# A fused attention and two-network kernel: VectorE, ScalarE and GpSimd work reordered around the second network's activation

**Trace summary.** The page is one execution under the profiler, slowest core; times in us unless marked ns, Lnnn a source line. Parts: engine busy times, 40 slices in busy tenths (PEclk is TensorE's granted clock), DMA queues, the critical chain, the costliest instruction groups (busy, mean ns, idle before and its releaser), DMA issues.

```text
span 610.4 us, 9025 instructions
## 1 busy us (share of the span) xinstructions
PE 596.9 (98%) x3322; PEld 472.9 (77%) x3322; DVE 470.6 (77%) x843; ACT 318.0 (52%) x628; POOL 253.9 (42%) x236
## 2 busy tenths in 40 slices
PE   8898999999999999999999999999999999999997
PEld 6676777777777778888887687777788888888885
DVE  5878887878665665778888678888888888877776
ACT  5856666647466543434343655444554454544442
POOL 5757777773222222266776323432222222222210
PEclk9999899999999999999999999999999999999999
DMA  8999232111111000222232100000100000100001
GB/s 301 317 360 263 73 107 55 39 39 50 49 38 42 30 1 0 63 93 84 90 104 86 35 0 1 0 2 1 63 7 1 1 0 2 69 1 1 1 0 69
DMA packets 29035, 38.72 MB, mean 63 GB/s; under 512 B 10816, under 2 KB 15424, under 8 KB 28992
## 3 DMA queue, kind: packets, MB, share of 16 engines
q1 hardware_dynamic: 28992, 38.15, 20.0%
HBM read 34.21 MB, written 3.15 MB: 61 GB/s over the span
## 4 chain that ended last, share of the span: by engine, by line
PE 77%; issue 11%; POOL 6%; DVE 4%; ACT 1%; POOLq 0%; DVEq 0%
PE ps L705 35%; PE ps L665 12%; PE ps L667 11%; PE ps L666 11%; POOL g_lo L495 3%; PE ps L642 2%; PE ps L606 2%; PE ps L624 2%; POOL wout_lo L483 1%; PE ps L731 1%; DVE arg L1022 1%; POOL win_lo L469 1%; DVE probs L983 1%; DVE arg L1024 1%; DVE probs L994 0%
## 5 line engine op out<-in xcount | busy, mean ns | idle before, releaser
L665 PE MATMUL ps<-x_hi,win_hi 128*128 128x512 f32 x384 | 154.2, 402 | 0.0
L667 PE MATMUL ps<-x_hi,win_lo 128*128 128x512 f32 x384 | 150.7, 392 | 0.0
L666 PE MATMUL ps<-x_lo,win_hi 128*128 128x512 f32 x384 | 150.0, 391 | 0.0
L495 POOL TENSOR_TENSOR g_lo<-g_raw,g_hi 128x512 fp32r<-128x512 f32 x45 | 58.3, 1295 | 183.3 <-ACT g_hi L860 179.2
L491 POOL TENSOR_TENSOR g_lo<-arg,g_hi 128x512 fp32r<-128x512 f32 x48 | 72.8, 1517 | 94.3 <-ACT g_hi L857 94.1
L919 ACT ACTIVATE arg<-arg,bias_halfpi 128x512 f32<-128x512 f32 x48 | 34.8, 724 | 115.2 <-DVE arg L1024 114.9
L665 PEld LDWEIGHTS ps<-x_hi,win_hi 128*128 128x128 f32 x384 | 72.0, 188 | 18.6 <-issue 2.3
L667 PEld LDWEIGHTS ps<-x_hi,win_lo 128*128 128x128 f32 x384 | 72.1, 188 | 16.4
L666 PEld LDWEIGHTS ps<-x_lo,win_hi 128*128 128x128 f32 x384 | 72.2, 188 | 15.2
L1082 DVE SCALAR_TENSOR_TENSOR tmp_b<-tmp_b 128x512 f32<-128x512 f32 x48 | 50.5, 1052 | 37.7 <-ACT tmp_b L936 37.7
L705 PE MATMUL ps<-wout_hi,g_hi 128*128 128x512 f32 x188 | 75.7, 402 | 2.4 <-DVE x_lo L1005 1.3
(11 more groups left out here) (93 smaller groups left out, 971.7 us busy)
## 6 DMA issues: line engine op xcount, KB each, us to landing
win_raw<-w_in_dram SPq DMA_DIRECT2D x32, 256.0 KB, 2.9
wout_raw<-w_out_dram SPq DMA_DIRECT2D x32, 256.0 KB, 3.1
k_t<-k_dram SPq DMA_DIRECT2D x8, 400.0 KB, 8.5
v_rows<-v_dram SPq DMA_DIRECT2D x4, 768.0 KB, 8.2
keys_ring<-kw_dram SPq DMA_DIRECT2D x16, 192.0 KB, 2.8
v_ring<-vw_dram SPq DMA_DIRECT2D x16, 192.0 KB
out_dram<-result SPq DMA_DIRECT2D x12, 256.0 KB, 2.2
q_ring<-q_dram SPq DMA_DIRECT2D x16, 128.0 KB, 2.7
```

The source lines that it names most:

```text
L495: nc.gpsimd.tensor_tensor(g2_lo[n % 3][:], g_raw[n % 2][:], g2_hi[n % 3][:].bitcast(F32), ALU.subtract).then_inc(g_lo_done, 1)
L665: nc.tensor.matmul(dst, win_hi[c][:, k, :], x_hi[t][k][:], start=(k == 0), stop=False)
L666: nc.tensor.matmul(dst, win_hi[c][:, k, :], x_lo[t][k][:], start=False, stop=False)
L667: last = nc.tensor.matmul(dst, win_lo[c][:, k, :], x_hi[t][k][:], start=False, stop=(k == KD - 1))
```

**Old kernel.**

- time, median of 3 runs (lowest, highest): 613.47 us (611.75, 613.59)
- the profiled execution: its own time, its span: 612.09 us, 610.4 us
- busy: TensorE matmuls, VectorE, ScalarE, GpSimd: 596.9, 470.6, 318.0, 253.9 us
- TensorE busy in 340 to 350 us, in 350 to 400, in 400 to 450: 8.73, 49.70, 49.13 us
- matmul records in the same three stretches: 37, 213, 210
- matmul records in 450 to 500 us: 218
- granted TensorE clock in 50 to 75 us; later: 0.93; 1.00

**Task.**

```python
# attention: q, k, v [2, 8, 768, 64]; block 32, window 16
k_sum = k.reshape(B, H, nb, block, D).max(axis=3)      # key maxima of each block
v_sum = v.reshape(B, H, nb, block, D).mean(axis=3)
# softmax over local scores (|i - j| < 16) and scores with k_sum, then times [v, v_sum]
x = attention output, 1536 tokens x 512

h = x @ w_in1; x = (h * np.cos(h)) @ w_out1            # first network, 512 -> 2048 -> 512
h = x @ w_in2                                          # second network
sp = np.where(h > 20.0, h, np.log1p(np.exp(np.minimum(h, 20.0))))
out = (h * np.tanh(sp)) @ w_out2
```

**Patch.** In the second network, VectorE clamps step n+1 before the finishing links of step n-1 instead of after them, and ScalarE takes the exponential of step n+1 behind the reciprocal of step n, before the high part of g. At the entry finish(STEPS) comes before square(STEPS+1); ScalarE takes the copies of the last y banks before the second step's logarithm, and the two weight casts after them; GpSimd's two splits follow a step later. In the first network the key maxima of batch 1 are taken in steps 4, 6, 7 and 8 instead of 3, 4, 5 and 6; the masks of pair 11 are put inside the argument reduction of step 3 instead of at the start of step 4; and GpSimd spreads the key maxima of a pair at the end of its step instead of at the start.

```diff
--- before.py
+++ after.py
@@ -68,6 +68,7 @@
 
     WARMUP = 10
     FILL = (0, 5, 1, 1, 0, 3)
+    LATE_KSUM = (4, 6, 7, 8)
     MEANS = {2: (0, 1, 2), 3: (3, 4, 5)}
     assert PAIRS == NT * FIRST and MIX == 2 * (PAIRS - FIRST)
 
@@ -541,8 +542,6 @@
 
             for n in range(2 * STEPS + 1):
                 j = FIRST + n // 2
-                if n < MIX and n % 2 == 0 and j + 2 < PAIRS:
-                    add_maxima(j + 2)
                 if 1 <= n < LAST - 1:
                     g_lo_part(n - 1)
                 if n == 1:
@@ -555,9 +554,11 @@
                     split_in(C + n - MIX - 1)
                 if MIX + LAG1 < n < STEPS - 1:
                     split_out(C + n - MIX - LAG1 - 1)
-                if n == STEPS:
+                if n == STEPS + 1:
                     split_in(2 * C - 2)
                     split_out(2 * C - 4)
+                if n < MIX and n % 2 == 0 and j + 2 < PAIRS:
+                    add_maxima(j + 2)
                 m = n - STEPS - 5
                 if 0 <= m < 2:
                     split_in(2 * C - 1, m)
@@ -925,27 +926,32 @@
                     wout_hi_part(C + n - MIX - LAG1 - 1)
 
             g_hi_part(STEPS - 1)
-            win_hi_part(2 * C - 2)
-            wout_hi_part(2 * C - 4)
             nc.scalar.preload_act_table_set("natural_log_exp_and_others")
+            def exp_h(n):
+                act.wait_ge(clamped, n - STEPS + 1)
+                nc.scalar.activation(tmp_b[n % 3][:], tmp_b[n % 3][:], ACT.Exp).then_inc(e_ready, 1)
+
+            exp_h(STEPS)
             for n in range(STEPS, 2 * STEPS + LAG2):
                 m = n - STEPS
                 nn, inv = tmp_b[n % 3], tmp_a[n % 2]
-                if n < 2 * STEPS:
-                    act.wait_ge(clamped, m + 1)
-                    nc.scalar.activation(nn[:], nn[:], ACT.Exp).then_inc(e_ready, 1)
                 if m > LAG2 and tile_ends(n, LAG2):
                     copy_finished(n - LAG2)
-                if m == 2:
+                if m == LAG1 - 1:
+                    copy_finished(STEPS - 1)
+                if m in (1, 2):
                     g_hi_part(n - 1)
+                if m == 1:
+                    win_hi_part(2 * C - 2)
+                    wout_hi_part(2 * C - 4)
                 if n < 2 * STEPS:
                     act.wait_ge(nn_ready, m + 1)
                     nc.scalar.activation(inv[:], nn[:], ACT.Ln, bias=bias_two[:]).then_inc(ln_ready, 1)
                     act.wait_ge(ln_ready, m + 1)
                     nc.scalar.activation(inv[:], inv[:], ACT.Exp, scale=-1.0).then_inc(inv_ready, 1)
-                if m == LAG1 - 1:
-                    copy_finished(STEPS - 1)
-                if 0 < m <= STEPS and m != 2:
+                if n < LAST:
+                    exp_h(n + 1)
+                if 2 < m <= STEPS:
                     g_hi_part(n - 1)
                 if m == 4:
                     win_hi_part(2 * C - 1)
@@ -1019,6 +1025,8 @@
                                                     op0=ALU.mult, op1=ALU.add))
                 if n == 1:
                     x_lo_part(FIRST)
+                if n == 3:
+                    mask_scores(FIRST + 3)
                 link(nc.vector.scalar_tensor_tensor(out=r[:], in0=turns[:], scalar=-PI2_LO, in1=r[:],
                                                     op0=ALU.mult, op1=ALU.add))
                 nc.vector.tensor_scalar(r[:], r[:], QUARTER, QUARTER - TURN, ALU.min, ALU.max).then_inc(r_ready, 1)
@@ -1051,7 +1059,7 @@
 
             for n in range(STEPS):
                 j = FIRST + n // 2
-                if 2 < n < MIX and n % 2 == 0 and j + 1 < PAIRS:
+                if 4 < n < MIX and n % 2 == 0 and j + 1 < PAIRS:
                     mask_scores(j + 1)
                 if n >= 1 and not tile_ends(n - 1, LAG1):
                     g_cos(n - 1)
@@ -1064,8 +1072,8 @@
                 reduce_argument(n)
                 if n == 0:
                     normalise(FIRST + 1)
-                if 3 <= n < 3 + NP:
-                    sum_keys(1, n - 3)
+                if n in LATE_KSUM:
+                    sum_keys(1, LATE_KSUM.index(n))
                 if tile_ends(n, LAG1):
                     t = (n - LAG1) // C
                     x2_lo_part(t, range(2))
@@ -1108,18 +1116,17 @@
             clamp(STEPS)
             square(STEPS)
             clamp(STEPS + 1)
+            finish(STEPS)
             square(STEPS + 1)
-            finish(STEPS)
             clamp(STEPS + 2)
             x2_lo_part(NT - 1, range(4))
             finish(STEPS + 1)
-            for n in range(STEPS + 2, 2 * STEPS):
-                if n < LAST:
-                    square(n)
+            for n in range(STEPS + 2, LAST):
+                square(n)
+                clamp(n + 1)
                 if n > STEPS + 2:
                     finish(n - 1)
-                if n < LAST:
-                    clamp(n + 1)
+            finish(LAST - 1)
             finish(LAST)
             g_lo_late(LAST)
             for d in (1, 3):
```

**Estimate beforehand.** The prediction took TensorE as the floor in the second network, with VectorE's loop losing 3.2 us. Its terms, 3.2 + 1.3 + 1.0 - 2.0 = 3.5 us, took 613.47 to about 609.9 us, range 606.6 to 612.2.

**After the run.** The kernel needs nearly the same time, 0.43% more.

The changed kernel takes 615.26 us (median of 8 runs, 614.36 to 616.60) against 613.00 for the kernel before beside it (8 runs, 610.96 to 613.93): ratio 1.0043, 95% interval 1.0029 to 1.0057. It is slower by about 2.3 to 2.6 us. The profiled execution is the longest of the eight (616.60 us, span 614.6), so the trace shows more than the medians do: its span is 4.2 us longer than that of the profiled execution before.

What follows compares the result with a forecast made beforehand.

Steps and rivals of the forecast that it cites:

- the first network's term: First network: the 2.08 us wait ahead of the transposes goes, but later copies and GpSimd maxima limit the gain to 1.0 us.
- strongest way to slower: First network: GpSimd's maxima behind weight splits hold six pairs' scores 1 us each; with half the loop won, 616; slower 0.04.
- the loop: Second network's steps: with the clamp ahead of finishing, VectorE's 0.70 us wait for ScalarE's exponential goes; all 3.2 us won back.
- tail: End of second network: one finish more, four 0.69 us operations, behind the wait for h, less 0.70 saved; about 2.0 us later.
- The masks ahead: First network: the 2.08 us wait ahead of the transposes is a mask of pair 11 behind a key maximum, and goes.
- The entry: Start of second network: TensorE's 1.27 us wait for the first network's banks to be copied and subtracted goes; 1.3 us won.

**Why the prediction was wrong.**

**Main cause, shown.** The slowdown comes from GpSimd spreading each pair's key maxima at the end of its step instead of at the start. With that move alone the kernel took 615.60 us, 0.59% over the kernel before; with the whole change but that move undone it took 611.74 us, ratio 0.9991; the change as it is took 615.26 us, ratio 1.0043. TensorE's scores wait for the maxima six times, 6.5 us in all, and start 0.10 us after they end; the kernel before had 2.5 us of waits before its transposes instead, of which 0.3 is left. A stretch of 3.5 to 4 us at about half of the full clock stands in both kernels (granted 0.53 before, 0.57 after), so it is not the difference. GpSimd works its program in order, so the maxima stand behind a low part that waits for ScalarE's cast and behind three split operations of 1.0 to 1.3 us; and as that cast stands on ScalarE behind the copy of the transposed probabilities, which waits for transposes that come behind the scores, the engines lock in a loop of 13.78 us a round, where the kernel before needs 13.10. The first two waits (2.19 and 1.86 us) come ahead of that loop, the other four (0.60 to 0.63 us) are in it. The Trainium skill, page TensorE: Matmul & The Clock Gate, section Architectural detail: the array is 16× 32×32, not 1× 128×128, states that each of GpSimd's processor cores takes its queue strictly first in, first out; the trace agrees, the maxima starting 1.26 us behind the start of the 1.30 us split ahead of them (98.81 and 100.07 us).

**The step that failed** is the first network's term. The prediction said that a 2.08 us wait goes, that the later maxima keep TensorE from running so far ahead, and that a gain of 1.0 us is left; measured, that stretch lost 4.0. It took the move as a cap on a gain and did not sum GpSimd's operations against the moment the scores need the maxima. The trace of the kernel before had it: the maxima started at 49.17 us, ahead of the low part; that low part and the splits behind it ended at 55.78, and the scores that need the maxima started at 53.84, 1.9 us sooner. In the changed kernel the maxima started at 56.43, and TensorE had stood ready for the scores since 54.62. The prediction did name this as its strongest way to slower, six pairs held by 1 us each, for 616 us, and gave slower a chance of 0.04. The mechanism was there, and the number of waits and their total were close (six, 6.5 us); the chance was wrong, and so was its sum: with half the loop won its terms give 617.6 us, and 616 with the whole loop. Without the move the change would still not have won the 3.5 us forecast: with the maxima back at the start of the step and the rest of the change kept, the kernel's ratio was 0.9991 (0.9979 to 1.0003), as loop and tail were mis-sized too.

**The masks ahead.** Right as a mechanism: the 2.08 us wait ahead of pair 10's transposes went. Small in the time: with the maxima back at the start of the step the first network took 276.05 us against 276.79, as waits of 0.60, 1.23 and 1.03 us behind the copy of the probabilities and the masks came in its stead; and the whole time had the same ratio, 0.9991, with the rest of the first network's part as without any change there.

**The entry**, forecast at 1.3 us, measured 1.47, in the way it was forecast: counted from the first network's last second product but three, the subtraction of the last y banks began at 23.53 us instead of 25.82, and the second network's first second product at 25.18 instead of 26.65.

**The loop**, forecast to give back all of 3.2 us, gave 2.1. The prediction put the 3.2 us down to a wait of 0.70 us that VectorE has in each step for ScalarE's exponential. That wait did go, but it was not by itself what lost the time: in the kernel before it stands at 460 us too, where VectorE's step is 5.35 us and TensorE loses nothing at 5.55. Past the entry, VectorE was slower than TensorE only in eight steps of 5.9 us, from 369 to 416 us, in which the square and the first link took up to 1.28 and 1.23 us beside GpSimd's subtractions instead of 0.69; six steps of TensorE took 5.89 us there, 2.0 us lost. In the changed kernel both operations are at 0.69 in the steady steps, since GpSimd's subtractions now fall beside VectorE's wait for TensorE (1.48 us a step) and its clamp. The rest of the 3.2 us lay at the entry and at a 0.54 us wait of TensorE for a GpSimd low part at 434 us. Of what the changed kernel did not win, 0.68 us is a new wait at the third second product of the second network, whose high part came late.

**The tail**, forecast at 2.0 us, cost 2.75: one finish more lies behind the last wait for h. VectorE's chain sets it from there on; the last low part comes 16.48 us after the start of the waiting clamp, before the change 13.73. The sizing left out that the first link of that finish takes 1.46 us beside a GpSimd subtraction, not 0.69. With the second network's part alone the kernel took 611.76 us, ratio 0.9991 (0.9978 to 1.0005): forecast as 2.5 us won, it won nothing that can be told from zero, since the tail takes what entry and loop give. With the last nine steps in the old order on VectorE and ScalarE it took 610.82 us, ratio 0.9974 (0.9963 to 0.9986), and the tail 1.2 us less.

**What to carry to other kernels.**

An operation that is short and early is not free to be moved behind others on an engine that works in order: sum what then stands ahead of it, the waits of those operations too, and set the end against the moment when its reader needs it; if the reader feeds what those operations wait for, the sum is a loop, and its length is the new step. Software pipelining (here a clamp of the next step ahead of a finish of the last) wins only where the loop is the bound, here eight steps, and lengthens the chain behind the last input; with the old order in the last steps the tail was 1.2 us shorter. An order that two engines share is changed on both: with it changed back on VectorE alone the kernel took 3 us more (618.23 us against 615.26). When a rival in a forecast can be priced from rows, price it before its chance is set.

**What the runs showed of the hardware.**

After some of TensorE's waits the granted clock fell, after others of about the same length it did not. In the kernel before, the stretch behind the 2.08 us wait (columns of this view: the stretch, its length, busy us and records of TensorE, weight loads, VectorE, ScalarE and GpSimd, granted clock, DMA share, GB/s):

```profile
61.00:64.50 3.50, 3.50 (x11) 2.32 (x11) 3.13 (x4) 3.47 (x11) 3.40 (x3) 0.53 0.00 0
```

In the changed kernel, behind the wait of 2.19 us and behind that of 1.86:

```profile
60.50:64.50 4.00, 4.00 (x34) 3.10 (x32) 3.90 (x5) 3.97 (x12) 3.47 (x3) 1.00 0.42 132
72.00:76.00 4.00, 4.00 (x25) 3.10 (x20) 1.54 (x10) 2.51 (x3) 3.71 (x4) 0.57 0.32 85
```

The clock was 0.53 and 0.57 of full speed on the mean over these stretches, about the lower of its two levels (1.2 of 2.4 GHz), behind the waits of 2.08 and 1.86 us. Behind the wait of 2.19 us, which ended at 56.81, it was full from 56 to 60.5 us too. With the maxima back at the start of the step, waits of 1.23 and 1.03 us left it full; behind the first of them:

```profile
72.00:76.00 4.00, 3.26 (x16) 2.56 (x16) 3.90 (x13) 3.97 (x10) 2.73 (x3) 1.00 0.02 4
```

A 128x512 fp32 VectorE operation of the second network with two inputs in SBUF takes 0.69 us alone and up to 1.28 us in the kernel before, 1.79 us in another run, beside a GpSimd subtraction. VectorE in the second network of the kernel before, the same kind of link twice:

```profile
371.42 1.23 DVE L1097 SCALAR_TENSOR_TENSOR g_raw<-tmp_b,tmp_a 128x512 f32<-128x512 f32 x1
372.68 0.69 DVE L1098 SCALAR_TENSOR_TENSOR g_raw<-g_raw,tmp_a 128x512 f32<-128x512 f32 x1
```

and GpSimd's subtraction at the time of the first:

```profile
370.90 1.19 POOL L469 TENSOR_TENSOR win_lo<-win_raw,win_hi 128x256 fp32r<-128x256 f32 x1
```

The Trainium skill, page SBUF — State Buffer, section SBUF: two separate sides, states that a VectorE operation with two SBUF inputs and a GpSimd operation that reads SBUF contend for one pair of ports, held for the whole instruction. The trace agrees: the first link ends at 372.65 us, 0.56 after the subtraction ends at 372.09, where alone it takes 0.69, and all 41 of these operations that took longer than 0.75 us in the second network of the kernel before end 0.54 to 0.56 us behind a GpSimd subtraction. In the changed kernel the clamps, whose input is in PSUM, fall beside GpSimd's subtractions (379.84 us beside one at 379.75) and stay at 0.69.
